# Another filling and order of the start-up in a chain of linear attention, gated MLP and soft mixture of experts

**Trace summary.** The page is one execution under the profiler, slowest core; times in us unless marked ns, Lnnn a source line. Parts: engine busy times, 40 slices in busy tenths (PEclk is TensorE's granted clock), DMA queues, the critical chain, the costliest instruction groups (busy, mean ns, idle before and its releaser), DMA issues.

```text
span 578.0 us, 15135 instructions
## 1 busy us (share of the span) xinstructions
PE 552.6 (96%) x6270; PEld 506.1 (88%) x6270; DVE 317.3 (55%) x632; ACT 301.4 (52%) x650; POOL 10.3 (2%) x28
## 2 busy tenths in 40 slices
PE   7859999999999999999999999999999999999983
PEld 6749899989989998999999999999999999998332
DVE  8849877857846664566455654665453224323304
ACT  3836745665674445445635474456444456563313
POOL 4010000000000000000000000000000000000000
PEclk9979999999999999999999999999999999999997
DMA  8983733524523331233223322332211396667728
GB/s 284 367 225 130 214 93 104 141 82 116 134 77 100 101 100 48 78 100 100 65 62 100 101 76 76 101 89 74 75 43 29 127 387 227 224 213 271 251 78 327
DMA packets 53734, 80.80 MB, mean 140 GB/s; under 512 B 4305, under 2 KB 33617, under 8 KB 53665
## 3 DMA queue, kind: packets, MB, share of 16 engines
q1 hardware_dynamic: 42160, 54.54, 29.6%
q10 hardware_dynamic: 10704, 22.13, 13.7%
q0 software_dynamic: 800, 3.15, 1.6%
HBM read 70.76 MB, written 9.04 MB: 138 GB/s over the span
## 4 chain that ended last, share of the span: by engine, by line
PE 88%; DMA 5%; ACT 2%; issue 2%; SPq 2%; DVE 1%; ACTq 0%; DVEq 0%
PE hps L1442 35%; PE acc L1574 34%; DMA spare<-w_in 4%; PE zps L1349 2%; PE mps L1476 1%; PE acc L1688 1%; PE mps L1642 1%; PE mps L1675 1%; PE mps L1371 1%; PE mps L1655 1%; DMA out<-obuf 1%; PE yps L1365 1%; PE zps L1355 1%; PE mps L1719 1%; PE hps L1719 1%
## 5 line engine op out<-in xcount | busy, mean ns | idle before, releaser
L1208 DVE TENSOR_TENSOR gl<-g,gh 128x384 fp32r<-128x384 f32 (+1 forms) x144 | 73.9, 513 | 202.4 <-ACT gh L900 201.7
L1442 PE MATMUL hps<-xh,wi_hi 128*128 128x384 f32 (+1 forms) x432 | 146.7, 340 | 8.2 <-issue 7.1
L1442 PE MATMUL hps<-xh,wi_lo 128*128 128x384 f32 (+1 forms) x432 | 137.6, 318 | 0.0
L1442 PE MATMUL hps<-xl,wi_hi 128*128 128x384 f32 (+1 forms) x432 | 137.4, 318 | 0.0
L1574 PE MATMUL acc<-wo_hi,gl 128*128 128x384 f32 x384 | 129.6, 338 | 0.0
L1574 PE MATMUL acc<-wo_lo,gh 128*128 128x384 f32 x384 | 129.5, 337 | 0.0
L1574 PE MATMUL acc<-wo_hi,gh 128*128 128x384 f32 x384 | 129.2, 336 | 0.0
L900 ACT ACTIVATE gh<-g 128x384 fp32r<-128x384 f32 (+1 forms) x144 | 70.5, 490 | 104.9 <-PE acc L1574 104.1
L889 ACT ACTIVATE g<-hps 128x384 f32<-128x384 f32 (+1 forms) x144 | 65.7, 456 | 82.0 <-PE hps L1442 80.9
L1442 PEld LDWEIGHTS hps<-xh,wi_hi 128*128 128x128 f32 x432 | 81.5, 189 | 16.8 <-issue 12.7
L1442 PEld LDWEIGHTS hps<-xl,wi_hi 128*128 128x128 f32 x432 | 81.8, 189 | 0.0
(11 more groups left out here) (253 smaller groups left out, 778.3 us busy)
## 6 DMA issues: line engine op xcount, KB each, us to landing
w1s<-w SPq DMA_DIRECT2D x16, 768.0 KB, 6.7
w2s<-w SPq DMA_DIRECT2D x16, 768.0 KB, 6.7
natural<-rknat ACTq DMA_DIRECT2D x21, 384.0 KB, 3.2
vn<-vnat SPq DMA_DIRECT2D x24, 192.0 KB, 2.6
tests<-wall SPq DMA_DIRECT2D x6, 768.0 KB, 14.1
out<-obuf SPq DMA_DIRECT2D x12, 384.0 KB, 3.9
raw<-dmaj ACTq DMA_DIRECT2D x20, 226.2 KB, 2.6
raw<-dmaj ACTq DMA_DIRECT2D x20, 225.8 KB, 2.6
```

Source lines behind the costliest of these rows:

```text
L1208: dve.tensor_tensor(out=gl[F % 2][:, 0:wide], in0=g32[F % 2][:, 0:wide], in1=gh[F % 2][:, 0:wide].bitcast(fp32), op=ALU.subtract).then_inc ...
L1442: last = pe.matmul(hps[F % 2][:, 0:wide], w[:, g, at:at + 128], v[i % 2][:, g, 0:wide], start=m == 0, stop=m == 3 * G - 1)
```

**Old kernel.**

| | us |
|---|---|
| median of 3 runs | 579.29 |
| all runs | 579.92, 574.47, 579.29 |
| the profiled execution | 579.92 |
| its span in the profile | 578.0 |

**Computes.**

```python
# attention: 4 batches, 8 heads, 768 steps, head width 48
for t in range(S):
    y[:, :, t] = einsum(r_t, state + u * k_t (x) v_t)
    state = w_t[..., None] * state + k_t (x) v_t
# MLP, d_ff 2048
h = x @ w_in
x = (h * sigmoid(1.702 * h)) @ w_out
# soft mixture of 8 experts with 4 slots each, hidden width 1024
logits = x @ phi
slot_in = softmax(logits, over tokens).T @ x
slot_out = relu(slot_in @ w1[e]) @ w2[e]        # per expert
out = softmax(logits, over slots) @ slot_out
```

**Patch.** The three blocks of five 512-wide filling matmuls become blocks of three 256-wide ones. Further blocks of three 256-wide ones are added: one between the two `permute` calls, two before `sum_bounds(0)`, one more between the two `sum_bounds`, and one behind them. On ScalarE `distances(3)` goes ahead of `high_first(1)`; on VectorE `bound_decays(1)` goes ahead of `rest_x(0)`. In the table some parts of the attention chunks move by one step, as do one low part of the weights and one split of x.

```diff
@@ -47,7 +47,6 @@
 W, RR, KK = range(3)
 SMALLEST = 1e-30
 WARM = (256, 256, 256)
-LONG_WARM = (512,) * 5
 WARM_UP = (512,) * 16
 TP = 6
 ON_ACT, ON_DVE = (0, 1, 2, 4), (3, 5)
@@ -364,16 +363,16 @@
                 assert (F, what) not in part_at
                 part_at[F, what] = n
 
-        place_parts(2, scan=1, invert=2, grow=2, weigh=3, decayed=3, turn=4, mask=7, across=6)
-        place_parts(3, load_n=5, scan=5, invert=6, grow=6, decayed=7, turn=8, weigh=9, across=9)
-        place_parts(4, load_w=7, load_k=9, load_r=10, load_n=11, scan=13, invert=14, grow=14, weigh=16, decayed=15, turn=16, across=19)
+        place_parts(2, scan=1, invert=1, grow=2, weigh=3, decayed=3, turn=4, mask=7, across=6)
+        place_parts(3, load_n=5, scan=5, invert=6, grow=6, decayed=7, turn=8, weigh=9, across=10)
+        place_parts(4, load_w=7, load_k=9, load_r=10, load_n=11, scan=13, invert=14, grow=15, weigh=14, decayed=15, turn=16, across=19)
         place_parts(5, load_w=15, load_k=16, load_r=17, load_n=18, scan=17, invert=18, grow=18, weigh=21, decayed=19, turn=20, across=23)
-        place_parts(6, load_w=19, load_k=20, load_r=21, load_n=22, scan=21, invert=23, grow=23, weigh=25, decayed=24, turn=25, across=27)
+        place_parts(6, load_w=19, load_k=20, load_r=21, load_n=22, scan=21, invert=22, grow=22, weigh=25, decayed=24, turn=24, across=27)
         meeting_at = {5: (None, 2), 9: (2, 3), 11: (3, None), 18: (None, 4), 22: (4, 5), 26: (5, 6)}
         for i in range(2, NST - 1):
             n, f = BASE[i + 1] + 1, NF * i
             place_parts(n, load_w=f - 8, load_k=f - 7, load_r=f - 6, load_n=f - 5, scan=f - 6, invert=f - 5, grow=f - 5,
-                        weigh=f - 2, decayed=f, turn=f, across=f + 4)
+                        weigh=f - 2, decayed=f - 1, turn=f, across=f + 4)
             place_parts(n + 1, load_w=f - 2, load_k=f - 1, load_r=f, load_n=f + 1, scan=f + 1, invert=f + 2, grow=f + 3,
                         weigh=f + 4, decayed=f + 5, turn=f + 5, across=f + 8)
             meeting_at[f + 3], meeting_at[f + 7], meeting_at[f + 11] = (n - 1, n), (n, n + 1), (n + 1, None)
@@ -399,7 +398,7 @@
                     gather = None
                 slots_of_work.append((NF * i + f, (i - 1, gather) if gather else None, soft.get(f) if i == NST - 1 else None))
         high_at = {3: 3, 5: 4, 7: 5, 9: 6, 11: 7}
-        low_at = {0: 2, 4: 3, 8: 5, 10: 6, 11: 7}
+        low_at = {0: 2, 4: 3, 8: 5, 10: 6, 12: 7}
         low_behind = {5: 4}
         slots_of_work += [(NF * NST + f, None, None) for f in range(2)]
         slots_of_work += [(None, (NST - 1, g), None)
@@ -410,7 +409,7 @@
             i, f = divmod(F, NF)
             if i + 1 == NST:
                 return None
-            m = splits[SIZES[i + 1]].get(f) if i else {13: 0, 14: 1}.get(f)
+            m = splits[SIZES[i + 1]].get(f) if i else {12: 0, 14: 1}.get(f)
             return None if m is None else (i + 1, m)
 
         def x_loads(i, m):
@@ -869,8 +868,8 @@
                 distances(2)
                 excesses(2)
                 high_first(0)
+                distances(3)
                 high_first(1)
-                distances(3)
                 excesses(3)
                 high_part(1)
                 high_part(2)
@@ -1155,8 +1154,8 @@
                 low_part(0)
                 first_output(1)
                 bound_decays(0)
+                bound_decays(1)
                 rest_x(dve, 0, 0)
-                bound_decays(1)
                 rest_x(dve, 0, 1)
                 dve.wait_ge(flag_psum, 1)
                 chain(dve.tensor_reduce(insum[:, :], acc[2][0:1, 0:SPAN], AX, ALU.max))
@@ -1509,9 +1508,9 @@
                 bonus_sums(0)
                 keep_warm(WARM)
                 state_sums(0)
-                keep_warm(LONG_WARM)
+                keep_warm(WARM)
                 outputs(0)
-                keep_warm(LONG_WARM)
+                keep_warm(WARM)
                 pe.wait_ge(front, 2)
                 pe.wait_ge(decayed_done, 2)
                 pe.wait_ge(scored, 2)
@@ -1521,16 +1520,19 @@
                 bonus_sums(1)
                 pe.wait_ge(y_done, 1)
                 state_sums(1)
-                keep_warm(LONG_WARM)
+                keep_warm(WARM)
                 outputs(1)
                 pe.wait_ge(scored, 4)
                 permute(0, permuted)
+                keep_warm(WARM)
                 pe.wait_ge(y_done, 2)
                 permute(1, permuted)
+                keep_warm(WARM + WARM)
                 pe.wait_ge(ones_made, 1)
                 sum_bounds(0)
+                keep_warm(WARM + WARM)
+                sum_bounds(1)
                 keep_warm(WARM)
-                sum_bounds(1)
                 pe.wait_ge(tested, len(ON_ACT))
                 pe.matmul(acc[2][0:1, 0:len(ON_ACT)], ones[:, :], outside[:, :], start=False, stop=True,
                           skip_group_check=True).then_inc(flag_psum, 1)
```

**Effect.** Change in run time: +0.61%.

| | before | after |
|---|---|---|
| median, 16 runs each, us | 576.70 | 581.16 |
| lowest and highest, us | 574.04 to 581.07 | 579.31 to 582.35 |
| the profiled execution, us | 579.92 | 579.11 |
| its span, us | 578.0 | 577.2 |

The kernel became slower: the ratio is 1.0061, with a 95% interval of 1.0041 to 1.0081. It is not the ratio of the two medians (1.0077) and comes nearer to that of the means (1.0065). The two traces do not show that difference between them, and a reader who compares their spans alone would find the change faster. The executions of before fall into two groups, nine of the sixteen at 574.0 to 576.9 us and seven at 578.9 to 581.1 us, and the traced one is of the upper group; that of after (579.11 us) lies at the lower end of its kernel's times. So the traces have to be compared stretch by stretch.

The account below looks back on a forecast made before the run. The prediction took TensorE, busy 96% of the span, to bound the kernel. From 579.3 us it took 0.2 us (restart) and 0.6 us (inverse scan), giving 578.5 us, within 573.8 to 581.5 us.

Parts of the forecast that it names:

- the moved inverse scan of chunk 2: VectorE behind the start-up: moved one step forward into the standstill, it frees some 1.2 us; counted as 0.6 us sooner.
- the other moved parts: Remaining moved entries of the tables: the prediction's sum of 579.3 - 0.2 - 0.6 us has no term for them.
- the one wait of 1.1 us: TensorE's one later wait for VectorE, for a low part of w_in, from which the scan's 0.6 us was counted.
- TensorE's restart behind the branch, at 39.53 us: End of TensorE's 7.15 us standstill behind the branch on the flag: should hardly move, 0.2 us sooner.
- The reading, that the standstill is a fetch of instructions: TensorE's 7.15 us behind the flag branch: read as an instruction fetch behind queued transfers, whose bytes the change doesn't move.
- The strongest way to be slower: Start-up: shorter filling lets the clock halve ahead of the flag, some 6 us double, about 585 us; slower by over 1%: 0.09.
- the flag matmul: TensorE in the start-up, at 29.90 us before: expected between 0.7 us sooner and 0.7 us later.
- The start-up's own sum: ScalarE in the start-up: the 1.57 us decay pass fills a 0.85 us wait, so the last test ends about 0.8 us sooner.

**Why the prediction was wrong.**

**What made the kernel slower: the moved parts of VectorE's work in the table.** With the table moves alone the ratio to before was 1.0055 (1.0016 to 1.0093); with them undone in the kernel after it was 0.9976 (0.9945 to 1.0006), against 1.0061 for the whole change. By the traces they cost 3.3 to 3.4 us between the fourth hidden step and the last. In the kernel that has only these moves, against before: 1.64 us because VectorE weighs the bonus of chunk 4 (1.8 us) ahead of the grown keys that TensorE's next transposes need; this was tried alone and cost the same. 1.29 us more because a low part of w_out stands behind a split of x whose data came late; this is read from the traces, where VectorE waited 0.86 us for that split and TensorE 1.05 us for the low part, and was not tried alone. 0.50, 0.60 and 0.24 us at later places, which were not tried one by one either. Against them stand 0.87 us gained in the hidden steps 11 to 14.

**The step that failed: the moved inverse scan of chunk 2 counted as 0.6 us sooner, and the other moved parts as nothing.** Of about ten moved entries in the tables only this one was priced, and the gain was taken from the one wait of 1.1 us that the trace of before showed. The other moves were left out of the sum without a reason, and together the moves brought a loss of 3.3 us. The trace of before had what was needed: the inverse scan of chunk 4, 0.69 us of grown keys, and TensorE's transposes of them only 0.44 us behind. Three operations of 1.8 us put in between can't be hidden there. With that one row alone changed, TensorE waited 1.45 us for the keys and the step took 4.06 us instead of 2.42 us. The kernel had too little slack at this place: it waited for VectorE once in before, but VectorE was busy 16.2 of 20 us between 60 and 80 us.

The gain itself came in size, but not by the step that the prediction gave for it, and that is luck. With the table moves alone the wait of 1.1 us fell away and the steps 11 to 14 took 0.87 us less. But VectorE was only 0.27 us earlier at step 9, since it lost 1.07 us of what the moved scan had freed in a wait for ScalarE at 45.73 us. In before it stood 0.78 us until ScalarE had the high part of step 10's GELU, behind the 1.6 us in which ScalarE moved the state of chunk 3 across; the change put that part one step later, and VectorE had its input 1.1 us sooner. This is read from the two traces and was not tried alone.

**That TensorE's restart behind the branch, at 39.53 us, would hardly move was wrong, and it mattered less than it seems.** The third hidden step started at 34.40 us in after. The reading, that the standstill is a fetch of instructions, fits all traces. The standstill is TensorE's branch itself, one instruction (view of its source line, before: duration in ns least, median and most, start in us):

```profile
L1543 PEldq COMPARE_BRANCH  x1: 7705/7705/7705, 31.8 to 31.8; - x1
```

VectorE's branch on the same flag took 0.08 us. TensorE's took 7.71 us in before, 5.51 us with the two start-up moves alone, 3.18 us with the one table row alone and 0.83 us in after. An instruction packet of 16 KB on queue 8 landed in before at 37.86 us and the branch ended at 39.48 us; in these other three it landed at 34.33, 33.61 and 32.43 us and the branch ended at 35.95, 35.29 and 33.98 us. In all eight traces the branch ended 1.5 to 1.7 us behind the landing. Whose instructions the packet holds the traces do not say. The Trainium skill, Runtime: NRT & Kernel Launch, section Instruction fetch mechanics, says that a taken branch whose target isn't in the current window forces a fetch by DMA before execution goes on. The traces agree in that no branch ended before the packet had landed. That the branch starts the fetch they do not show: in three of the eight the packet was under way before the branch, in after from 31.38 us with the branch at 33.15 us. The error was to tie the restart to the bytes still queued. Nothing was run to hold the fetch apart from the rest, so why the packet comes sooner in one execution than in another stays open.

Most of a gain there is given back, too. The four kernels in which TensorE stood still for at most 2.5 us took 22.3 to 23.1 us from step 3 to step 11, where before took 21.5 us. The two of them with the start-up's filling changed and the tables of before took another 0.9 us from 14 to 16, with a wait for a split of x of 0.7 and 0.8 us. After was 5.89 us ahead at step 3 and 0.83 us ahead at the end. With the tables of before, its start-up took 1.79 us more from step 3 to the last than that of before, and the table moves took the other 3.27 us.

**The strongest way to be slower, the clock falling to half ahead of the flag, came about but is not the cause.** The prediction gave 585 us to this rival. The clock stood at half for 6.83 us, and the flag matmul came 1.53 us later, where at most 0.7 us had been allowed. But with the filling alone the ratio was 0.9992 (0.9959 to 1.0024), and with all of after's start-up and the old tables 0.9976 (0.9945 to 1.0006). Nor is the fall tied to the shorter filling: the kernel with one table row changed has the long filling and stood at half from 20.02 to 23.43 us. The start-up's own sum had ScalarE's last test end 0.8 us sooner; in after it ended 0.42 us sooner. With the two moves alone the flag matmul came at 28.72 us, sooner than in each of the four traces with the start-up of before (29.18 to 30.39 us), so the order helped, by an amount that the traces don't fix.

**The time of before was read from three runs.** Their median of 579.29 us belongs to the upper of two groups; over sixteen runs it is 576.70 us. The forecast of 578.5 us thus meant 0.8 us faster than a number that was 2.6 us too high. The measured 581.16 us lies inside the stated range of 573.8 to 581.5 us, but on the side of slower: that is the width of the range and not its reasoning. The medians differ by 4.5 us; by the ratio the loss is 3.5 us, with an interval of 2.4 to 4.7 us, and the 3.3 us of the traces lie in it. The traced execution of after was one of its fastest, so what the slower ones add isn't shown.

**What to carry to other kernels.**

When a schedule table is changed, walk every moved entry: what is pushed behind it, who reads that, and how long before the reader. A part moved ahead of a producer costs nearly its full length if the producer was already just in time (here 1.64 of 1.8 us), and a part that can wait for a transfer must not stand ahead of one that can't wait. Time freed on an engine is a gain only if nothing else that it needs comes later: here VectorE waited for ScalarE instead. When executions fall into groups, do not compare two traces by their spans; measure between the same matmuls in both, and let stretches that nothing touched say how exact that is.

**What the runs showed of the hardware.**

TensorE's branch over code that isn't run took 0.8 to 8.3 us in eight traces, and ended 1.5 to 1.7 us behind the landing of a 16 KB instruction packet in each; the packet itself took 1.05 to 1.75 us while the 16 DMA engines were full (share 1.00 in before between 36 and 38 us). TensorE then stood still for up to 7.7 us. The two traces of before have 7.2 and 7.6 us; since both are of the upper group, it isn't shown that this is what parts the two groups of its times.

The granted clock fell to half in the middle of work, not only in long idle times: in after it fell at 17.68 us, while TensorE was busy 1.81 of the 2.5 us before 17.5 us. In before, busy 1.37 us of the 2.5 us from 17.5 us on, it stayed at full. In the kernel with one table row changed it fell at 20.02 us, behind 2.5 us in which TensorE was busy for 1.64 us. What decides is not shown. Where the start-up stood at half for 6.83 us, the kernel was not slower than before (ratio 0.9976, with the tables of before).
